# Attention with each score computed once: queries on partitions, exponentials turned by TensorE, v's product on two halves of the array's columns

**Profile.** The page is one execution under the profiler, slowest core; times in us unless marked ns, Lnnn a source line. Parts: engine busy times, 40 slices in busy tenths (PEclk is TensorE's granted clock), DMA queues, the critical chain, the costliest instruction groups (busy, mean ns, idle before and its releaser), DMA issues. The chain is left out here.

```text
span 1230.8 us, 17795 instructions
## 1 busy us (share of the span) xinstructions
PE 1146.4 (93%) x5864; PEld 937.6 (76%) x5865; DVE 585.5 (48%) x991; ACT 545.1 (44%) x997; POOL 466.2 (38%) x476
## 2 busy tenths in 40 slices
PE   3997999999999538999999999889999999999997
PEld 2786888888888326888888888668878878878886
DVE  3664666676666222222212122176556556556554
ACT  3664657666665303222222222265445445445444
POOL 4333555444333123465445664322222222222221
PEclk9998999999999868999999999889999999999999
DMA  3159122225212926578786677400000000000000
GB/s 106 45 163 291 49 73 85 75 55 170 72 54 70 340 92 243 197 239 293 260 301 243 236 276 251 155 22 18 18 35 18 18 34 17 17 35 18 1 35 18
DMA packets 70175, 145.81 MB, mean 118 GB/s; under 512 B 24280, under 2 KB 38360, under 8 KB 67296
## 3 DMA queue, kind: packets, MB, share of 16 engines
q0 software_dynamic: 14496, 84.94, 20.0%
q1 hardware_dynamic: 55616, 60.07, 15.9%
HBM read 76.83 MB, written 30.41 MB: 87 GB/s over the span
## 5 line engine op out<-in xcount | busy, mean ns | idle before, releaser
L360 PE MATMUL out_ps<-pT,v 128*66 128x288 f32 x640 | 189.2, 411 | 23.5 <-DMA v<-in_v_dram 21.6
L1357 POOL TENSOR_TENSOR gl<-rc,gh 128x512 fp32r<-128x512 f32 (+1 forms) x80 | 92.9, 1183 | 301.0 <-ACT gh L1485 301.0
L569 DVE TENSOR_REDUCE mx<-sc_ps 128x1 f32<-128x576 f32 x160 | 121.2, 758 | 146.3 <-PE sc_ps L322 141.9
L977 POOL TENSOR_TENSOR ring<-raw,ring 128x1024 f32 (+1 forms) x64 | 151.1, 2395 | 46.9 <-DMA ring<-raw 46.8
L455 ACT ACTIVATE ering<-st_ps,esc 128x576 f32<-128x576 f32 x160 | 118.5, 741 | 68.5 <-PE st_ps L322 57.9
L579 DVE SCALAR_TENSOR_TENSOR pT<-st_ps,thr,ering 128x576 f32<-128x576 f32 x160 | 128.6, 803 | 30.4 <-ACT ering L455 30.4
L360 PEld LDWEIGHTS out_ps<-pT,v 128*66 128x66 f32 x640 | 84.4, 139 | 55.4 <-issue 23.2
L1388 PE MATMUL c_h<-c_xT,ring 128*128 128x512 f32 (+2 forms) x320 | 120.8, 377 | 3.1 <-DVE c_xT L1509 3.1
L1389 PE MATMUL c_h<-c_xT,ring 128*128 128x512 f32 (+2 forms) x320 | 120.7, 377 | 0.0
L321 PE MATMUL st_ps<-qhh,khl 128*128 128x288 f32 x320 | 120.2, 391 | 0.0
L1390 PE MATMUL c_h<-c_xT,ring 128*128 128x512 f32 (+2 forms) x320 | 119.8, 374 | 0.0
(11 more groups left out here) (199 smaller groups left out, 2397.0 us busy)
## 6 DMA issues: line engine op xcount, KB each, us to landing
ring<-raw POOLq DMA_DIRECT2D x16, 2048.0 KB, 10.7
raw<-in_moe_w_dram POOLq DMA_DIRECT2D x14, 2048.0 KB, 9.7
rows_in<-zeros SPq DMA_DIRECT2D x8, 1536.0 KB, 13.2
q_in<-in_q_dram SPq DMA_DIRECT2D x64, 144.0 KB, 2.9
k_in<-in_k_dram SPq DMA_DIRECT2D x64, 144.0 KB, 2.8
xs<-rows_in SPq DMA_DIRECT2D x25, 256.0 KB, 3.7
slots_out<-ys SPq DMA_DIRECT2D x25, 256.0 KB, 4.1
v<-in_v_dram SPq DMA_DIRECT2D x32, 128.0 KB
```

Source lines behind the costliest of these rows:

```text
L360: nc.tensor.matmul(out_ps[0:VW, 0:HALF], v1[n % 2][:, c, :], pT[n % 2][c][:, h * HALF:(h + 1) * HALF], start=c == 0, stop=c == CH - 1).the ...
L569: nc.vector.reduce_max(mx[n % 2][:, c:c + 1], halves(sc_ps), AX_XY).then_inc(s_max, 1)
L977: ins = nc.gpsimd.tensor_tensor(ring[:, bass.ds(side, 1), 2 * u + 1, w].rearrange("p o w -> p (o w)"), raw[u][:, w], ring[:, bass.ds(side, ...
```

**Starting point.**

| what | value |
|---|---|
| median of 3 runs | 1234.93 us (1233.67 to 1235.82) |
| the profiled execution | 1232.68 us, of it a span of 1230.8 us |
| PE busy | 1146.4 us, 93% of the span |
| DVE, ACT, POOL busy | 585.5, 545.1, 466.2 us |
| first matmul | 14.65 us |
| attention's heads and last batch's routing | to 464.3 us (the barrier) |
| experts | 464.3 to 801 us |
| dense layer | 801 us to the end |

**Computes.**

```python
# 4 batches x 8 heads, 576 rows, head size 64; thresholded softmax
scores = scale * np.matmul(q, k.transpose(0, 1, 3, 2))       # scale = 1/8
thresh = np.max(scores, axis=-1, keepdims=True) - tau
scores = np.where(scores >= thresh, scores, -1000000000.0)
scores = scores - np.max(scores, axis=-1, keepdims=True)
attn = np.exp(scores)
attn = attn / (np.sum(attn, axis=-1, keepdims=True) + 1e-09)
x = np.matmul(attn, v)                                       # 2304 rows x 512 after the heads are joined
...
# layer 2: each row goes to the one of 8 experts with the largest logit xn @ en.T / tau
h = np.maximum(x[mask] @ w1[e], 0.0)                         # 512 -> 1024
out[mask] = gate_w[mask, None] * (h @ w2[e])                 # 1024 -> 512
...
# layer 3: dense, softplus between two products (512 -> 2048 -> 512)
```

**Change tried.** In words:

- `scores` is the only score product. Its PSUM tile has three buffers (`NS` = 3). `row_max` writes the negated maximum (`nmx`), the exponential reads the same tile with `nmx` as its bias, `limits` makes the thresholds of two chunks in one small instruction, and `mask` reads the tile a third time and also writes the sum of each row (`accum_out`). `neg_max`, `max_lo`, `max_T`, `m_rows` and the third split of k are gone.
- `turn` and `turn_rest` transpose the masked exponentials on TensorE, 25 transposes a head, into `t_ps` (one buffer) and `o_ps`; ACT copies them out in `turned` (5 a head) and `turned_rest` (1 a head).
- `values` is 5 pairs of products with 64 output partitions and 320 columns. The first of a pair writes partitions 0 to 63 of `o_ps` (queries 0 to 319), the second partitions 64 to 127 (queries 256 to 575, whose first 64 lie in both).
- The scale and the split of q move to POOL (`q_hi`); `den_add` on POOL adds 1e-9 to the sums.
- `out_T` is 5 products with 72 columns as before with 74.
- `split_first` waits for the first expert's weights at step 7, not 5, and its eight pieces lie later.
- `CAP` grows, and the eight zero fills are one tile each (256 KB), issued when all of attention is routed; the last scatter no longer waits for them.
- Warm-up: 26 matmuls are added on TensorE behind the last `rank`, and the 24 at the start of `experts` become 9.

```diff
-            def scores_T(i, c):
...
-                product(halves(st_ps[(CH * n + c) % 2]), c, khl[b4], qhh[b4], kh1[b4], qlm[b4], s_st)
+            def scores(g):
+                if g >= NS:
+                    pe.wait_ge(s_p, g - NS + 1)
...
+            def turn(g, b=None):
+                if g:
+                    pe.wait_ge(s_te, g)
...
+                pe.wait_ge(s_p, g + 1)
+                w = P if c < FULL else LASTQ
+                for kc in range(FULL):
+                    ins = nc.tensor.transpose(t_ps[:, kc * w:(kc + 1) * w], prob[n % 2][c][0:w, kc * P:(kc + 1) * P],
+                                              ident[0:w, 0:w])
...
+            def values(n, keys):
+                for kc in keys:
+                    rows = P if kc < FULL else LASTK
+                    for h in range(2):
+                        ins = nc.tensor.matmul(o_ps[h * D:(h + 1) * D, 0:HQ], v1[n % 2][0:rows, kc, :],
+                                               turned_p(n)[0:rows, kc, 2 * P * h:2 * P * h + HQ],
+                                               start=kc == 0, stop=kc == FULL)
...
+            def step(i):
+                for k in range(CH):
+                    g = CH * i + k
+                    scores(g)
+                    turn(g - LAG, batch_at(i, 2) if k == 2 else None)
+                    if k == 0:
+                        values(i - 2, (4,))
+                    if k == 1:
+                        out_T(i - 2)
+                    if k == 2:
+                        turn_rest(i - 1)
+                    if k == 3:
+                        values(i - 1, (0, 1))
+                    if k == 4:
+                        values(i - 1, (2, 3))
```

On ACT and DVE (`LAG` = 3, as on TensorE):

```diff
+            def step(i):                       # ACT
+                for k in range(CH):
+                    g = CH * i + k
+                    turned(g - LAG)
+                    if k == 2:
+                        turned_rest(i - 1)
+                    exp_(g)
+                    if k == 0:
+                        out_copy(i - 2)
+                    if k == 1:
+                        o_copy(i - 2)
+                    if k == 3:
+                        k_hi(i + 2)
...
+            def step(i):                       # DVE
+                for k in range(CH):
+                    g = CH * i + k
+                    row_max(g)
+                    limits(g)
+                    mask(g - 1)
+                    if k == 0:
+                        rden_(i - 2)
```

On SP, and the warm-ups on TensorE:

```diff
-                if i == batch_end(B - 2) + 3:
-                    sp.wait_ge(s_tail, 1)
-                    for e in range(E):
...
+            stages(step)
+            sp.wait_ge(s_tail, 1)
+            for e in range(E):
+                at = sp.value_load(tail_row[0:1, e:e + 1], min_val=0, max_val=E * CAP - P)
+                sp.dma_start(xs_dram[bass.ds(at, P), :].rearrange("p (h d) -> p h d", h=2),
...
+            rank(B - 1)
+            pe.wait_ge(rt.s_w[0], 1)
+            warm_up(nc, sc_ps[0][:, 0:BANK], unit(0), 26)
...
-            warm_up(nc, wu_ps, ring[:, 0, 0, :], 24)
+            warm_up(nc, wu_ps[:, :], ring[:, 0, 0, :], 9)
```

More of the change, by code:

```diff
@@ L33 @@
 QUARTER = KD * F1
[L34 to L35 removed]
+CAP = N + P
 WORK = 45568
@@ L97, in __init__, with attention @@
         self.s_raw = [sem(f"s_raw{i}") for i in range(2)]
-def attention(nc, sem, pb, areas, ident, XF, XR, raw, ring, first, rt, emb_en, qT, kT, v, tau, emb, moe_tau, w1, w2, xs_dram):
+def attention(nc, sem, pb, areas, ident, XF, XR, raw, ring, first, rt, emb_sb, qT, kT, v, tau, emb, moe_tau, w1, w2, xs_dram):
     ar, ar2 = areas
-    VW = D + 2
-    OW = VW + E
+    OW = D + E
+    NS = 3
+    HQ = 2 * P + REM
+    LASTK = LASTQ = REM + 2
+    AT = (0, P, HQ, HQ + P, 2 * P)
     q_in = [ar(f"q_in{i}", [P, S], F32) for i in range(2)]
@@ L225, in attention @@
     v_h = v.rearrange("b h s d -> (b h) s d")
-    LEAD = 3
     CONSTS = 12
+    SCALES = 5
     X_OPS = 2
+    CHUNKS = CH * HEADS
+    LAG = 3
     def stages(body):
-        for i in range(-1, HEADS + 3):
+        for i in range(-1, HEADS + 2):
             body(i)
@@ new lines, in turned @@
+            def turned(g):
+                if not 0 <= g < CHUNKS:
+                    return
+                n, c = divmod(g, CH)
+                act.wait_ge(s_t, g + 1)
+                if c == 0 and n >= 2:
+                    act.wait_ge(s_pv, n - 1)
+                w, m, o = (P, FULL, P) if c < FULL else (REM, CH, LASTQ)
+                nc.scalar.activation(turned_p(n)[:, 0:m, AT[c]:AT[c] + w],
+                                     t_ps[:, 0:m * o].rearrange("p (k q) -> p k q", q=o)[:, :, 0:w],
+                                     ACT.Copy).then_inc(s_te, 1)
@@ L465, in m_rows @@
-            def m_rows(i):
-                if not live(i):
-                    return
-                act.wait_ge(s_mT, i + 1)
-                for rows, w, n in ((slice(D, P), 0, FULL * P), (slice(0, D), FULL * P, REM)):
-                    nc.scalar.activation(qlm[i % 4][D:P, w:w + n], tr_ps[rows, 0:n], ACT.Copy).then_inc(s_mrow, 1)
-            def out_copy(i, h):
-                n = i - 2
+                act.wait_ge(s_r, n + 1)
+                if n >= 2:
+                    act.wait_ge(s_pv, n - 1)
@@ new lines, in _, with row_max, limits @@
+            for t in v1:
+                ins = nc.vector.memset(t[0:LASTK - REM, FULL, :], 0.0)
+            ins.then_inc(s_v0, 1)
+            dve.wait_ge(s_cst, SCALES)
+            def row_max(g):
+                if not 0 <= g < CHUNKS:
+                    return
+                dve.wait_ge(s_sc, g + 1)
+                at = g % 4
+                nc.vector.reduce_max(nmx[:, at:at + 1], halves(sc_ps[g % NS]), AX_XY, negate=True).then_inc(s_max, 1)
+            def limits(g):
+                if not 0 <= g < CHUNKS or g % 2 == 0:
+                    return
+                dve.wait_ge(s_max, g + 1)
+                w = slice(g % 4 - 1, g % 4 + 1)
+                nc.vector.tensor_scalar(thr[:, w], nmx[:, w], -1.0, taup[:, :], ALU.mult, ALU.subtract).then_inc(s_thr, 1)
@@ L831, in step @@
             def step(i):
-                write_x(i)
-                q_lo(i)
-                max_lo(i)
-                k_lo(i)
+                q_hi(i + 2)
+                q_lo(i + 2)
+                k_lo(i + 2)
+                den_add(i - 1)
+                write_x(i - 2)
                 if i == 0:
@@ L842, in step @@
                         scatter(b, chunks)
-            q_lo(-2)
-            k_lo(-2)
+            for n in range(1):
+                q_hi(n)
+                q_lo(n)
+                k_lo(n)
             stages(step)
```

467 lines of the change are left out of this document (196 added, 271 removed).

**Estimate beforehand.** TensorE, never idle in steady state, was taken as the bound. Start 11.3, filling 2, heads 316.8, draining 10.6, then 17.1 and 9.65 make 367.5 against 473.95; with the rest unchanged, 1128.4 us, range 1102 to 1195.

**Effect.** New time over old: 0.9524, so faster.

The changed kernel takes 1175.77 us (median, 1175.21 to 1176.25) against 1234.35 beside it: ratio 0.9524, 95% interval 0.9507 to 0.954. It is 58.6 us faster, where 106.5 were forecast. 1175.77 is inside the range, and 47 us above the number.

The account below looks back on a forecast made before the run.

Parts of the forecast that it names:

- The likeliest case: v's half products side by side on TensorE, period 9.4 to 10.5 us, 1112 to 1148 us in all; chance 0.59.
- rival 1: v's half products on TensorE run one behind the other: period 11.8 to 12.2 us, 1189 to 1202 us; chance 0.20.
- Rival 2: Waits between TensorE, DVE and ACT set attention's pace: period 10.6 to 11.5 us, 1151 to 1180 us; chance 0.12.
- The steady head: 9.9 forecast: One attention head: 9.1 us of TensorE products, waits bringing 9.5, plus 0.4 for division changes; 9.1 to 10.5.
- The sum of products: TensorE's work per head: scores 2.65, transposes 2.75, `out_T` 1.07, v's product 2.67 side by side; 9.1 us.
- 0.4 for changes of the array's division, 0 to 0.98: Six changes a head between whole-array and half-array products on TensorE cost 0.4 us, from nothing to 0.98.
- the 0.4 for `out_T`'s wait: At k = 1 `out_T` waits about 0.4 us for ACT's copy of v's product, which stands behind an exponential.
- 32 x 9.9: Attention's steady stretch: 32 heads at a period of 9.9 us each, 316.8 us.
- 2.5 times at some 0.2: `limits` on DVE runs 2.5 times a head at some 0.2 us each, including its wait for the maximum.
- The two holes: Removed waits: 8.7 us at POOL's step 5 for weights, 21.6 for the last v behind zero fills; 30 of 106.5.
- Filling and draining: Attention's ends: 2 us to fill for the first head, 10.6 us from the last scores to `choose_a`.
- rival 4: Gaps keep TensorE's clock at 1.2 GHz: 15 to 17 us a head, 1291 us or more, a slowdown; chance 0.03.

**Why the prediction was right in direction and 47 us short.**

The likeliest case, halves side by side at 9.4 to 10.5 us a head, had 1112 to 1148 us of its own, and 1175.77 is outside it. The products are as that case has them; the time is inside the whole range only because room was left there for rivals 1 and 2. That is luck as far as the causes go.

- **The steady head: 9.9 forecast, 10.06 the floor.** The sum of products held, and so did the choice that carried most: the halves side by side (2.67 us for v's product), rival 1 at 12.1 us being what the same-half run shows. The term "0.4 for changes of the array's division, 0 to 0.98" measured its upper bound. Each of the three groups of v's product takes 0.16 over its instructions, 0.48 a head, and each of the five groups of scores starts with a first distance of 0.22 to 0.24 instead of 0.13, 0.5 a head: 1.0. The second part falls also behind `out_T` and behind transposes, so it isn't the division alone. Against it, the 0.4 for `out_T`'s wait isn't there: it waits three times in 32 heads, 1.6 us in all. Net 0.16 a head, 5 us.
- **The step that failed: "32 x 9.9", a period without irregular steps.** From the first head's output copy to the last's are 347.65 us, where 31 x 9.9 = 306.9 were counted: 40.7 over, 5 of it the floor, the rest steps that wait for DVE or for v, with the low clock behind the waits. One column instead of two takes 20.4 of that out (327.22); SP's order and it take 25.0 (322.68), and the spread weights 28.8 (318.87). Of the 12 that remain 5 are the floor above, and 7 stand mostly in the steps with the routing, at the first batch above all (11.68 and 13.83 us, with TensorE granted 0.50 for part of it); what they wait for was not tried.
- **Within it, `limits` was costed by its own length** ("2.5 times at some 0.2"). The trace of before has one small DVE instruction from SBUF to SBUF in the loop, the reciprocal (0.18 us each time, never with POOL running beside it), and I bounded `limits` by neighbours that read PSUM. That other engines can hold it was in no term and in no rival. The sign was there to be read: one of three `key` instructions took 0.97 us before the change, ending 0.05 us behind a split on POOL, where the other two took 0.19:

```profile
166.70 2.38 POOL L826 TENSOR_TENSOR ring<-first,ring 128x1024 fp32r<-128x1024 f32 x1
...
168.16 0.97 DVE L623 TENSOR_TENSOR key<-key,down 128x40 f32<-128x40 f32 x1
```

- **Rival 2** named DVE's row sums, which cost 0.08, and ACT's copies, which wait little. By its size and place (waits between engines, 1151 to 1180) that rival is what happened on top of the likeliest case; its cause was another.
- **v was taken as always in time.** I checked the last head's v only. The move of the weights' wait freed POOL, as forecast (9.2 us), but three big transfers still meet a load of v: the 4 MB at step 4, their casts, and the next expert's load. TensorE waits three times, 8.6 us; v ahead in SP's queue takes 12 us out of attention.
- **The two holes** were forecast at 8.7 and 21.6 with 3 back. They measured 9.2, and 18.2 net: five come back rather than three. The fills are issued 1.44 us apart (8 in 11.49), not 1, and on two queues 2.4 of the 5.5 us in the changed kernel go.
- **Filling and draining** took 27.6 us (12.16 to the first output copy at 37.02, and 384.67, the last, to 387.43) where 22.5 were counted. A wait of 3.89 us ahead of `emb_T` is in it, and 6.6 us at a granted clock of 0.50 behind that wait (23.0 to 29.6); how the rest divides wasn't tried.
- **The clock.** TensorE was granted 0.97 in the middle, so rival 4, which needed the low level for more than half of attention, did not come. What it describes has a small part all the same, which no term of the sum held: the 20 us at 0.50 behind six waits, up to 10 us by the estimate above. No run sets the waits and the clock apart. Nine warm-ups left the first products of `experts` at the low level, 2.4 us of length, and the run with 24 shows that they are hidden.

**What to carry to other kernels.**

A period from one regular step is a floor, not a mean: list the distances between all repetitions, and ask of each step that carries something extra (weights, a scatter, a routing) which queue it fills and what stands in it. When an instruction moves to an engine where it had no like, its length is not its cost: look at which other engine may hold what it reads and writes. A cheap way to test that is to change its shape and leave its place. And look at the granted clock behind each wait of TensorE: a wait can be paid twice.

**What the runs showed of the hardware.**

- Two products on different 64-column halves of the array overlap whole, in either order of issue: eight instructions of 320 columns in 1.23 us, against 2.30 on one half (0.27 apart). The Trainium skill ("TensorE: Matmul & The Clock Gate", Part 3, Measured speedup vs the span model) gave 3.4 us a head by its factor for three products, an estimate; measured were 3.15 with the changes to and fro, and 2.67 without them.
- Going from whole-array products to halves and back costs 0.16 us a group, and the first product of another kind some 0.1. The Trainium skill ("TensorEngine Tiling (Array Packing)", Key Properties) says that a change of tiling mode drains TensorE; the 0.16 us are in line with a drain, which no trace here shows as such.
- A DVE instruction of 128x2, from SBUF to SBUF, ran 0.23 to 2.94 us beside POOL, and 20 of the 34 long ones ended with a POOL instruction; of 128x1 it ran 0.21 to 0.22 in all of 85.
- Behind six waits of 0.7 to 3.8 us in attention TensorE was granted 0.50, 20 us together; score products start 0.24 us apart there instead of 0.13.
